# Late weight halves formed while the first gather is under way, and the gathered tokens transposed block by block

**Trace summary.** One profiled execution on the slowest core, in us unless ns is written; L12 is line 12 of the kernel. 1 busy time (PEld: TensorE's weight loads), 2 busy tenths in 40 slices (PEclk: granted clock), 3 DMA queues, 4 the chain that ended last, 5 costly groups with the idle time before them and its releaser, 6 DMA issues.

```text
span 879.3 us, 19065 instructions
## 1 busy us (share of the span) xinstructions
PE 831.8 (95%) x7000; PEld 778.6 (89%) x7000; DVE 531.5 (60%) x1108; ACT 317.0 (36%) x630; POOL 265.3 (30%) x266
## 2 busy tenths in 40 slices
PE   3999998847999999999999999999999999999995
PEld 3888886527999999999999999999999999999995
DVE  7688894666576658565756585668556752542210
ACT  2344445542225322522262226133513442252332
POOL 8345440020025203511251134024402530341233
PEclk9799999986999999999999999999999999999998
DMA  6677664230023101300130023002300320230000
GB/s 185 173 196 195 197 181 137 115 138 33 2 73 87 39 0 72 98 27 0 72 98 27 0 72 107 18 0 84 113 0 1 112 84 1 72 100 28 1 1 27
DMA packets 28298, 65.14 MB, mean 74 GB/s; under 512 B 5216, under 2 KB 11360, under 8 KB 28256
## 3 DMA queue, kind: packets, MB, share of 16 engines
q1 hardware_dynamic: 25184, 55.12, 20.3%
q0 software_dynamic: 3072, 9.44, 3.3%
HBM read 55.10 MB, written 9.44 MB: 73 GB/s over the span
## 4 chain that ended last, share of the span: by engine, by line
PE 84%; DVE 8%; issue 4%; POOL 2%; DMA 1%; SPq 1%; ACT 1%; DVEq 0%; POOLq 0%; ACTq 0%
PE bank L1033 15%; PE bank L1035 14%; PE bank L1034 14%; PE bank L1110 7%; PE bank L1111 6%; PE bank L1112 6%; PE bank L995 4%; PE bank L941 3%; PE bank L979 3%; PE bank L928 2%; PE bank L961 2%; PE bank L1132 2%; PE bank L972 1%; PE bank L947 1%; PE bank L922 1%
## 5 line engine op out<-in xcount | busy, mean ns | idle before, releaser
L475 POOL TENSOR_TENSOR h_lo<-sq_h,h_hi 128x384 fp32r<-128x384 f32 x128 | 141.8, 1107 | 439.9 <-ACT h_hi L596 439.9
L868 DVE SCALAR_TENSOR_TENSOR sq_h<-bank,relu_h 128x384 f32<-128x384 f32 x128 | 71.2, 557 | 132.8 <-ACT relu_h L591 127.8
L1033 PE MATMUL bank<-x_hi,wi_hi 128*128 128x384 f32 x384 | 132.1, 344 | 0.4 <-DVE x_lo L862 0.4
L1110 PE MATMUL bank<-wo_hi,h_hi 128*128 128x384 f32 x384 | 131.6, 343 | 0.7
L1035 PE MATMUL bank<-x_hi,wi_lo 128*128 128x384 f32 x384 | 129.6, 337 | 0.0
L1111 PE MATMUL bank<-wo_lo,h_hi 128*128 128x384 f32 x384 | 129.6, 337 | 0.0
L1112 PE MATMUL bank<-wo_hi,h_lo 128*128 128x384 f32 x384 | 129.3, 337 | 0.0
L1034 PE MATMUL bank<-x_lo,wi_hi 128*128 128x384 f32 x384 | 128.7, 335 | 0.0
L596 ACT CAST h_hi<-sq_h 128x384 fp32r<-128x384 f32 x128 | 65.7, 514 | 148.1 <-DVE sq_h L868 148.1
L591 ACT ACTIVATE relu_h<-bank 128x384 f32<-128x384 f32 x128 | 62.8, 491 | 93.9 <-PE bank L1035 92.5
L583 ACT ACTIVATE h_hi<-bank 128x384 fp32r<-128x384 f32 x64 | 31.5, 492 | 159.2 <-PE bank L1035 159.2
(11 more groups left out here) (167 smaller groups left out, 1560.4 us busy)
## 6 DMA issues: line engine op xcount, KB each, us to landing
raw<-in_w SPq DMA_DIRECT2D x48, 512.0 KB, 4.0
a_sb<-in_alpha SPq DMA_DIRECT2D x48, 96.8 KB, 2.4
k_sb<-in_k SPq DMA_DIRECT2D x48, 96.0 KB, 2.4
q_sb<-in_q SPq DMA_DIRECT2D x48, 96.0 KB, 2.5
v_sb<-in_v SPq DMA_DIRECT2D x24, 192.0 KB, 3.0
x_rows<-x_row SPq DMA_DIRECT2D x24, 192.0 KB, 2.7
staged<-in_w_out SPq DMA_DIRECT2D x6, 512.0 KB, 8.6
raw<-in_w_in SPq DMA_DIRECT2D x3, 512.0 KB, 7.4
```

The costliest lines, as they stand in the source:

```text
L475: gp.tensor_tensor(h_lo[:, (FB1 + m) % NB, :], sq_h[:, m % 2, :], h_hi[:, (FB1 + m) % NB, :].bitcast(fp32), ALU.subtract).then_inc(s_sqlo, 1)
L868: V.scalar_tensor_tensor(sq_h[:, m % 2, :], h_ps[(DB + FB1 + m) % NB][:, 0:CAP], 0.0, relu_h[:, m % 2, :], ALU.max, ALU.mult).then_inc(s_f ...
L1033: T.matmul(ps, w_hi, m_hi_, start=start, stop=False)
L1110: T.matmul(ps, h_hi[:, o, toks], wo_hi[:, cols], start=(m == 0), stop=False)
```

**Old kernel.**

| | us |
|---|---|
| median of 3 runs (lowest to highest) | 880.52 (879.87 to 880.81) |
| profiled execution | 881.3, span 879.3 |
| PE busy | 831.8 (95%) |
| DVE, ACT, POOL busy | 531.5 (60%), 317.0 (36%), 265.3 (30%) |
| the three gather issues on POOL, at 190.44, 191.91 and 193.78 | 1.17, 1.56 and 1.97 |
| DVE forms three expert low parts | 191.42 to 194.92 |
| PE idle ahead of the transposes | 11.73 |
| granted PE clock, 180 to 185, 185 to 190, 190 to 210, 210 to 220 | 1.00, 0.92, 0.50, 0.85 |

**Computes.**

```python
def _attn_ref(q, k, v, alpha):            # (4, 8, 768, 48)
    for t in range(S):
        state = alpha[:, :, t, :, None] * state + np.einsum('bhd,bhe->bhde', k[:, :, t], v[:, :, t])
        y[:, :, t] = np.einsum('bhd,bhde->bhe', q[:, :, t], state)

def _moe_ref(x, w_gate, w1, w2):          # x (3072, 384), w1 (8, 384, 1024), w2 (8, 1024, 384)
    cap = N // E
    flat = (x @ w_gate).flatten()
    order = np.argsort(-flat)
    for idx in order:
        tok, e = (int(idx) // E, int(idx) % E)
        if assigned[tok] >= 0 or counts[e] >= cap:
            continue
        assigned[tok] = e
        counts[e] += 1
    for e in range(E):
        mask = assigned == e
        out[mask] = np.maximum(x[mask] @ w1[e], 0.0) @ w2[e]

def _moe2_ref(x, w_in, w_out):            # w_in (384, 2048), w_out (2048, 384)
    r = np.maximum(x @ w_in, 0.0)
    return (r * r) @ w_out
```

**Change tried.** Of the twenty-four jobs of the shared weights' low halves, four run ahead of the search as before, one (not two) runs after each of the eight replies, four run after the search as before, and the last eight (pieces 8 to 11) run on PE after the gathers' numbers have been counted. ACT rounds all twelve high halves and the first three pieces of the expert, and only then copies out those last eight. Pieces 8 to 11 are staged in a place of their own, behind the buffer of the gathered rows. DVE waits with the expert's low parts until POOL has issued the three gathers. Each gather of the first round signals a semaphore of its own, and PE transposes the three column blocks of a gathered block as soon as it is there; the three banks are then complete only after the third block.

```diff
+    LATE = 8
@@ buffers
-            staged = sb("staged", [P, 3 * SLOTS, PIECE], fp32, between)
+            staged = sb("staged", [P, LATE - SLOTS, PIECE], fp32, between)
+            sb("over_xg", [P, 4 * DB * F1 + TB * DM - DB * F1 - (LATE - SLOTS) * PIECE], fp32, between)
+            staged_late = sb("staged_late", [P, PC_FIX - LATE, PIECE], fp32, between)
@@ gpsimd, fetch
-                                          ).then_inc(s_xg, 16)
+                                          ).then_inc(s_xg_first[tb] if isinstance(r, int) and r == 0 else s_xg, 16)
...
             fetch(0, range(TB))
-            pool.wait_ge(s_xg, 16 * TB)
+            pool.sem_inc(s_asked, 1)
+            for tb in range(TB):
+                pool.wait_ge(s_xg_first[tb], 16)
             pass_ids()
@@ scalar
             for n in range(PC_FIX + 1):
                 if n < PC_FIX:
                     high_fixed(n)
-                if n > 0:
+                if 0 < n <= LATE:
                     low_fixed(n - 1)
...
             for n in range(PC_EXP):
                 high_piece(0, n)
                 if n == 2:
+                    for m in range(LATE, PC_FIX):
+                        low_fixed(m)
                     token_columns(0)
@@ vector
             open_round(1)
+            dve.wait_ge(s_asked, 1)
             low_piece(0, 0)
@@ tensor, token_columns
-                need(pe, s_xg, r * (16 * TB) + 16 * TB)
+                if isinstance(r, int) and r == 0:
+                    pe.wait_ge(s_free, DB)
+                    for tb in range(TB):
+                        pe.wait_ge(s_xg_first[tb], 16)
+                        for db in range(DB):
+                            last = T.transpose(h_ps[db % NB][:, tb * P:(tb + 1) * P], xg[:, tb, db * P:(db + 1) * P], ident[:])
+                            if tb == TB - 1:
+                                last.then_inc(s_unit, 1)
+                    return
+                need(pe, s_xg, r * (16 * TB))
@@ tensor, main
             for h in range(HANDS):
                 serve(0, h)
                 if h < 2 * STEPS and h % 2 == 1:
-                    low_fixed(h + 3, h + 5)
+                    low_fixed(4 + h // 2, 5 + h // 2)
                 elif h == 2 * STEPS + 1:
-                    low_fixed(h + 3, h + 7)
-                    assert h + 7 == 2 * PC_FIX
+                    low_fixed(4 + STEPS, 2 * LATE)
+            low_fixed(2 * LATE, 2 * PC_FIX)
             pe.wait_ge(s_fix, 2 * PC_FIX)
             token_columns(0)
```

More of the change, by code:

```diff
@@ L258, in gla_greedy_moe_ffn_kernel @@
         s_xg = sem("s_xg")
+        s_xg_first = [sem(f"s_xg_first{i}") for i in range(TB)]
+        s_asked = sem("s_asked")
         s_unit = sem("s_unit")
@@ L319, in stage @@
                 return raw[:, n, :]
-            return staged[:, n - SLOTS, :]
+            if n < LATE:
+                return staged[:, n - SLOTS, :]
+            return staged_late[:, n - LATE, :]
         assert PC_FIX == 4 * SLOTS and PC_FIX % SLOTS == 0 and PC_EXP % SLOTS == 0 and PC_EXP == 6
@@ L484, in ffn @@
                 if more:
-                    need(pool, s_xg, r * (16 * TB) + 2 * 16 * TB)
+                    need(pool, s_xg, r * (16 * TB) + 16 * TB)
                     pass_ids()
             fetch(0, range(TB))
-            pool.wait_ge(s_xg, 16 * TB)
+            pool.sem_inc(s_asked, 1)
+            for tb in range(TB):
+                pool.wait_ge(s_xg_first[tb], 16)
             pass_ids()
```

**Forecast.** Until 213 us it took the kernel as a serial chain with no product-bound stretch, so time removed passes whole to the end: 6.4 + 1.2 + 0.7 + 1.6 - 1.0 = 8.9 us, thus 871.6 us, between 867.8 and 875.6 us.

**Effect.** Run time went up by 0.52%.

| | before | after |
|---|---|---|
| median of 17 runs each, us | 880.36 (876.07 to 882.92) | 884.07 (879.90 to 887.41) |
| ratio after to before | | 1.0052, 95% interval 1.0036 to 1.0067 |
| profiled execution, us (span) | 881.3 (879.3) | 887.22 (885.0) |
| first answer of the search | 153.05 | 152.36 |
| first gather issue on POOL | 190.44 | 190.08 |

The search is no shorter, although PE has one job less in each step: 37.4 us from the first answer to the first issue before, 37.7 after. The gather lands 2.4 us earlier on the clock of the span, and then the transposes start 8.8 us behind it. In these two traces the loss lies between 198 and 210 us, and the gain hoped for in the search was lost between 153 and 184 us. The profiled execution of the changed kernel, at 887.22 us, is one of its slowest: the spans of the two traces differ by 5.7 us, the medians by 3.7 us.

A forecast was written before the change was run, and what follows sets the result against it.

The forecast's parts named there:

- The shorter search steps: Search: with one job a step, steps two to four gain 0.42 us each, fifth about 0.4, plus late steps and hand-over: 6.4 us.
- strongest case for a slower kernel: Search: PE idles more, clock stays at half, late jobs take twice as long, transposes wait some 10 us: 882.5 us; slower 0.03.
- The three late steps: Late search steps: one job ends before DVE's comparison does, so each of the three gains 1.22 us.
- the hand-over: After the search's last reply: the hand-over gains about 1.0 us.
- The late jobs: Behind the gather: four jobs fill the banks, four wait for ACT, whose last copy comes 1 us behind the landing: 1.0 us lost.
- The gather's issues: Gather on POOL: with DVE waiting, issues of 1.17, 1.56 and 1.97 us all take 1.17: 1.2 us less.
- The blockwise transposes: PE after the gather: two blocks done early and a faster clock, against nine transposes in 2.15 us at half clock: 0.7 us.
- The clock behind the gather: After 209.21 us: if the eight late jobs hold up the clock, 0.50 from 190 to 210 us before, about 1.6 us won.

**Why the prediction was wrong.**

The kernel was forecast at 871.6 us, 8.9 us faster. It took 884.07 us, against 880.36 before. The main cause is that both places where the change takes or moves TensorE work hit something that the sum held constant: the clock in the search, and ScalarE's program order at the gather. Undoing the two with small edits (matmuls whose results nobody reads in the gaps of the search, and ScalarE's late copies put ahead of the expert's third piece) brought 874.73 us. Alone, the first gave 879.40 us and the second 878.97 us, so the losses are about 4.7 and 5.1 us, together 9.8 us against the 9.3 us measured for both.

**The shorter search steps, put at 6.4 us, gave nothing.** The failed step was to carry the durations at full clock over to a step (DVE's comparison, PE's count, DVE's answer, PE's reply) with half the jobs. In the first one-job step the granted clock fell from 1.00 (2.4 GHz) to 0.50 (1.2 GHz) and stayed there for some 30 us. A step took 3.60 us, against 3.50 us before. Matmuls without purpose in the gaps (fillers) held the clock at 1.00 through the search and cut the time from first answer to first gather issue from 37.7 to 32.9 us. The prediction knew this path: its strongest case for a slower kernel had the clock fall in the search and the transposes wait some 10 us beyond the gather's landing, with 882.5 us. But a slower kernel was given a chance of only 0.03, although the change cuts PE's work in exactly the steps that kept it busy. The fall itself is not special to this kernel: three traces of kernels with two jobs after every reply have it at the same place (that of the kernel before doesn't), and there the clock was back 3.4 us later. With one job it didn't come back. Filling the one gap ahead of the first count only moved the fall from 153.6 to 156.9 us (886.13 us), two jobs in the first two steps brought the clock back and the next one-job steps lost it again (882.64 us), and two jobs in the first four steps, one in the last four, had it at 1.00 through all eight (one trace, 874.92 us, with the late copies put first and two waits changed as well). What in the chip decides this is open; the traces show only which kernels kept the clock. In the Trainium skill, page TensorE: Matmul & The Clock Gate, section "A second HAM failure mode: psum-queue depth-cycling", frequent short idle times between groups of matmuls made the clock of another kernel swing between its two levels. These traces agree in part: from 150 us to the fall no pause of PE was longer than 0.61 us, and with the first gap filled none was longer than 0.39 us; but with one job a step the clock fell and stayed low instead of swinging.

**Even with the clock held, the size was too large.** First answer to first issue shrank by 4.5 us against the kernel before (37.4 to 32.9), not 6.4 (the forecast's own parts add up to 6.3). The three late steps gave 2.8 us of the 3.7 forecast, the hand-over 0.5 of 1.0. The sum implied late steps of 2.28 us, with the answer 0.45 us behind the comparison. They took 2.42 us without fillers and 2.58 us with them; the count's first part stands behind the job in PE's order.

**The late jobs, put at a loss of 1.0 us, cost 8.8 us between the gather's landing and the transposes.** The prediction named the right chain: four banks, four more jobs behind ScalarE, ScalarE behind the expert's third piece, its load behind the last high halves. What failed was the time put on it: the last copy was set 1 us behind the gather's landing, with no working from the load and from the four jobs behind it. In fact the load left at 190.94 and its piece was rounded by 198.06; PE stood idle for 5.7 us with all banks full, the clock fell, and then four more jobs had to run and be copied out, three of them at half clock: 8.3 us from the restart at 198.70 to the transposes at 206.97. The slow search isn't the reason, for with its clock held by fillers the transposes still started 8.2 us behind the gather's last signal. With the load's wait for the high halves dropped the jobs resumed 4.2 us earlier and the kernel took 880.18 us. With ScalarE's copies put first it took 878.97 us. With two jobs per reply again, and therefore only four late ones, which fit the banks, it took 878.87 us.

**The gather's issues, put at 1.2 us, gained 1.6 us, for another reason than was thought.** The second and third issue took 0.96 us each and not 1.56 and 1.97, as forecast in kind. But DVE's new wait didn't do it. On the kernel before, with that wait, DVE started its low parts at 193.25 us, ahead of the second issue at 193.75, and the issues took 1.56 and 1.97 us as ever. In the changed kernel DVE was late because the expert's first load was late: ScalarE rounded that piece from 192.87 us on, and DVE followed at 194.05, behind the last issue. A wait for the first gathered block did hold DVE back and gave 0.96 us. The late loads also had a price that the sum didn't have: they ran beside the gather, and its last signal came 8.10 us behind the first issue, where 6.07 us were measured with the fillers and the copies put first and the loads let go before it, and 8.18 us in the same kernel without the last of these edits. The Trainium skill, page SBUF — State Buffer, section "Who interferes with whom", has a DVE instruction with two SBUF inputs contend with a GpSimd instruction that reads SBUF. The traces agree as far as these issues go, at 0.96 against 1.56 and 1.97 us; that an issue is such a reading instruction, no run shows.

**The blockwise transposes, put at 0.7 us, are worth 0.74 us and were not had.** On the kernel before they cut 3.26 us to 2.52 us. In the changed kernel all three blocks had long landed when the late jobs let PE at them, and nine transposes ran in a row.

**The clock behind the gather, put at 1.6 us, was sized right for the two answers and was not had either.** In two traces with nearly the same start of the next round, at clock 0.97 and 0.50, its first two answers were 4.84 and 6.42 us apart; the medians of those two kernels don't show this gain. In the changed kernel the answers were 6.16 us apart (215.31 to 221.47), against 6.49 us before. The last jobs and the transposes had brought the clock back to 1.00 from 204.8 us on, but PE then waited 1.95 us for x_lo, and at 211.7 us the clock fell to half until 218.5 us.

**What to carry to other kernels.**

Work taken from TensorE in a latency-bound chain may be what holds its clock: price the thinner steps at both levels of the clock, and move real work so that the steps with the longest waits on other engines keep it. Moving work behind a wait moves it in every engine's program order, so ask of each engine what its next instruction waits for and how many buffers stand between; here one order of ScalarE's copies decided over 5 us. A load that such a wait holds back can also land beside another transfer: here this took 2 us more for the gather. A signal put behind several DMA issues in GpSimd's program doesn't say that they are done: here it was given while two of three were still to come. Wait for something that the transfers themselves signal.

**What the runs showed that was not expected.**

- The clock fell at the start of the search in kernels with two jobs a step too, and came back 3.4 us later. With one job a step it didn't come back for 30 us.
- TensorE at half clock looked as busy as before: 9.07 of 10 us from 160 to 170 us, against 8.95 at full clock, with half the jobs done. That busy share at half clock didn't bring the clock back; it rose at about 184 us, where four jobs ran behind each other from 181.4 us on.
- Adding useless work made the kernel 4.7 us faster.
- With DVE's low parts, and the weight loads that they release, out of the way, the last gathered block was there 5.8 us behind the first issue instead of 10.1 us. The shorter issues explain 1.6 us of these 4.3 us. In another pair of kernels, with issues of 0.96 us in both, loads beside the gather cost 2.1 us (8.18 against 6.07), so the loads are likely most of the rest.
- The best kernels, with fillers and late copies in order (874.73 and 873.93 us) or with the jobs divided by the length of the step (874.92 us, with fillers 873.14 us), lie 5 to 7 us below the kernel before (0.9926 to 0.9944 of its time), and none is clearly ahead of the others.
